# Score sums in two buffers, decays in one, and a new order in SyncE's line of transfers

### What does this kernel compute?

```python
for t in range(S):
    state = alpha[:, :, t, :, None] * state + einsum('bhd,bhe->bhde', k[:, :, t], v[:, :, t])
    y[:, :, t] = einsum('bhd,bhde->bhe', q[:, :, t], state)
x = y.transpose(0, 2, 1, 3).reshape(3072, 384)
h = x @ w_in1                       # 384 -> 2048
g = h if h >= 1 else 0 if h <= -1 else (h + 1)**2 / 4
x = g @ w_out1                      # 2048 -> 384
h = x @ w_in2
out = (h * clip(h + 3, 0, 6) / 6) @ w_out2
```

### Which lines change?

`sS` becomes two tiles, used in turn by even and odd units, so the first sum of a unit waits for the transfers of the unit two before it and not of the last one. `ba` becomes one tile, so a unit's decays are loaded only when those of the unit before have been used. In SyncE's line the sums (`write_S`, eight transfers) and the next decays (four) go ahead of the key ends (`write_e`) in all units but the first, where only the decays do. In the opening the tokens of the attention (`load_tm`) go ahead of weight groups 3 to 7, whose splits into high and low parts move partly from unit -1 into unit 0. GpSimd's `from_chunk` is one slot earlier in unit -1. The renaming of `sS`, `ba` and their semaphores elsewhere is left out below.

```diff
-        ba = [sb("ba0", [P, 2, ROWS, D]), sb("ba1", [P, 2, ROWS, D])]
+        ba = sb("ba", [P, 2, ROWS, D])
         prod = sb("prod", [P, 2, ROWS, D])
-        sS = sb("sS", [P, GROUPS * (SUB * ROWS + SUB)])
+        sS = [sb("sS0", [P, GROUPS * (SUB * ROWS + SUB)]), sb("sS1", [P, GROUPS * (SUB * ROWS + SUB)])]
...
-        sS6 = sS[:, :].rearrange("p (g x) -> p g x", g=GROUPS)
-        sSh = sS[:, :].rearrange("p (h x) -> p h x", h=2)
+        sS6 = [x[:, :].rearrange("p (g x) -> p g x", g=GROUPS) for x in sS]
+        sSh = [x[:, :].rearrange("p (h x) -> p h x", h=2) for x in sS]
...
-        W_SPLIT = {(-2, 11): 0, (-2, 12): 1, (-2, 13): 2, (-1, 13): 3, (-1, 14): 4, (0, 5): 5, (0, 8): 6, (0, 11): 7}
+        W_SPLIT = {(-2, 11): 0, (-2, 12): 1, (-2, 13): 2, (0, 1): 3, (0, 3): 4, (0, 5): 5, (0, 8): 6, (0, 11): 7}
...
-                        src = sSh[i:P:4, h, 0:ROWS * ROWS].rearrange("p (j i) -> p j i", j=ROWS)
+                        src = sSh[b % 2][i:P:4, h, 0:ROWS * ROWS].rearrange("p (j i) -> p j i", j=ROWS)
...
-                if b >= 2:
-                    sp.wait_ge(s_qt, 3 * (b - 1))
-                    sp.wait_ge(s_kh, 5 * (b - 1))
-                    sp.wait_ge(s_dpad, b - 1)
-                if b < UNITS:
-                    raw(sp, ba[b % 2], alpha, b, s_ra[b % 2])
+                sp.wait_ge(s_qt, 3 * b)
+                sp.wait_ge(s_kh, 5 * b)
+                sp.wait_ge(s_dpad, b)
+                raw(sp, ba, alpha, b, s_ra)
...
                 if unit_ok(a):
                     load_kS(n + 1)
                     load_tm(n + 1)
-                    next_q(b + 1)
+                    if u == -1:
+                        load_w(sp, 3)
+                        load_w(sp, 4)
+                    if u == 0:
+                        load_w(sp, 6)
+                    if u > 0:
+                        next_q(b + 1)
                     load_kS(n + 2)
-                    gap(a)
-                    load_S(n + 2)
-                    load_v(n + 2)
-                    load_tm(n + 2)
-                    if b + 1 < UNITS - 1:
+                    if u == -1:
+                        load_v(n + 2)
+                        load_tm(n + 2)
+                        load_w(sp, 5)
+                        load_S(n + 2)
+                        gap(a)
+                    else:
+                        gap(a)
+                        load_S(n + 2)
+                        load_v(n + 2)
+                        load_tm(n + 2)
+                    if u == 0:
+                        load_w(sp, 7)
+                    if u > 0 and b + 1 < UNITS - 1:
                         next_k(b + 1)
                     load_kS(n + 3)
                     load_S(n + 3)
                     load_v(n + 3)
                     load_tm(n + 3)
-                    next_alpha(b + 1)
+                    if u <= 0:
+                        next_q(b + 1)
+                        next_k(b + 1)
                 if unit_ok(b):
                     n = PAIRS * b
                     if b:
                         load_v(n)
                     write_k(b)
                     write_q(b)
+                    if unit_ok(b + 1):
+                        next_alpha(b + 1)
+                    if b:
+                        write_S(b)
                     write_e(b)
                     load_kS(n)
                     load_tm(n)
                     if b + 1 == UNITS - 1:
                         next_k(b + 1)
-                    write_S(b)
+                    if b == 0:
+                        write_S(b)
                     load_S(n)
                     if b:
                         load_v(n + 1)
                     load_S(n + 1)
-                for j in {-2: (3, 4, 5), -1: (6, 7)}.get(u, ()):
-                    load_w(sp, j)
...
-            raw(sp, ba[0], alpha, 0, s_ra[0], (2, 3))
+            raw(sp, ba, alpha, 0, s_ra, (2, 3))
             sp.wait_ge(s_pzero, 1)
             for p in range(PAIRS):
                 sp.dma_start(d_p[:, p], pT[0:R, 0]).then_inc(s_dzero, 16)
             next_q(1)
             next_k(1)
-            next_alpha(1)
             for u in range(-2, UNITS - 1):
...
                 dve.wait_ge(s_prod, ROWS * b + i + 1)
-                if i == 0 and b:
-                    dve.wait_ge(s_So, 128 * b)
+                if i == 0 and b >= 2:
+                    dve.wait_ge(s_So, 128 * (b - 1))
                 nc.vector.reduce_sum(sums, of, axis=AX.X).then_inc(s_red, 1)
             def block_ends(b):
...
         def _(pool):
             def decay_keys(b, i):
                 if i == 1:
-                    pool.wait_ge(s_ra[b % 2], 64 * (b // 2 + 1))
+                    pool.wait_ge(s_ra, 64 * (b + 1))
                 else:
                     pool.wait_ge(s_kh, 5 * b + i - 1)
                 pool.wait_ge(s_prod, ROWS * b + i)
-                by = ba6[b % 2][:, :, i:i + 1, :].to_broadcast([P, GROUPS, i, D])
+                by = ba6[:, :, i:i + 1, :].to_broadcast([P, GROUPS, i, D])
                 nc.gpsimd.tensor_tensor(bk6[b][:, :, 0:i, :], bk6[b][:, :, 0:i, :], by, ALU.mult).then_inc(s_kh, 1)
...
             def slot(u, s):
                 a, b = u + 1, u + 2
                 k, part = place(s)
-                if unit_ok(a) and part == 0:
+                if a == 0:
+                    if s == 0:
+                        from_chunk(0)
+                    if part == 2 and k + 1 < PAIRS:
+                        from_chunk(k + 1)
+                elif unit_ok(a) and part == 0:
                     from_chunk(PAIRS * a + k)
                 for b, i in rows_at(u, s):
```

More of the change, by code:

```diff
@@ L151, in gated_attention_ffn @@
         staged = x_mid[:, 0:5].rearrange("p u c t -> p (u c t)")
-        ring = [ba[0][:, :, :, :].rearrange("p h r d -> p (h r d)")[:, j * DM:(j + 1) * DM] for j in range(3)] + \
+        ring = [ba[:, :, :, :].rearrange("p h r d -> p (h r d)")[:, j * DM:(j + 1) * DM] for j in range(3)] + \
                [prod[:, :, :, :].rearrange("p h r d -> p (h r d)")[:, j * DM:(j + 1) * DM] for j in range(3)]
@@ L158, in groups @@
             return t.rearrange("p h (g r) d -> p (h g) r d", r=SUB)
-        bq6, bk6, ba6 = [groups(x) for x in bq], [groups(x) for x in bk], [groups(x[:, :, :, :]) for x in ba]
+        bq6, bk6, ba6 = [groups(x) for x in bq], [groups(x) for x in bk], groups(ba[:, :, :, :])
         prod6 = groups(prod[:, :, :, :])
-        sS6 = sS[:, :].rearrange("p (g x) -> p g x", g=GROUPS)
-        sSh = sS[:, :].rearrange("p (h x) -> p h x", h=2)
+        sS6 = [x[:, :].rearrange("p (g x) -> p g x", g=GROUPS) for x in sS]
+        sSh = [x[:, :].rearrange("p (h x) -> p h x", h=2) for x in sS]
         d_q = nc.dram_tensor("d_q", [2, PAIRS, U, D], F32, kind="Internal")
@@ L170, in gated_attention_ffn @@
         s_pzero, s_ident, s_i2, s_const, s_dzero = (sem(x) for x in ("s_pzero", "s_ident", "s_i2", "s_const", "s_dzero"))
-        s_rq, s_rk, s_ra = ([sem(f"{x}{j}") for j in range(2)] for x in ("s_rq", "s_rk", "s_ra"))
+        s_rq, s_rk = [sem("s_rq0"), sem("s_rq1")], [sem("s_rk0"), sem("s_rk1")]
+        s_ra = sem("s_ra")
         s_prod, s_red = sem("s_prod"), sem("s_red")
@@ L743, in _ @@
             raw(act, bq[0], q, 0, s_rq[0])
-            raw(act, ba[0], alpha, 0, s_ra[0], (0, 1))
+            raw(act, ba, alpha, 0, s_ra, (0, 1))
             load_v0(0)
@@ L788, in row @@
                     keys, each = bk6[b][:, :, 0:i + 1, :], bq6[b % 2][:, :, i:i + 1, :].to_broadcast([P, GROUPS, i + 1, D])
-                    of, sums = prod6[:, :, 0:i + 1, :], sS6[:, :, i:i + ROWS * i + 1:ROWS]
+                    of, sums = prod6[:, :, 0:i + 1, :], sS6[b % 2][:, :, i:i + ROWS * i + 1:ROWS]
                 else:
@@ L792, in row @@
                     keys, each = bk[b][:, :, 0:j, :], bq[b % 2][:, :, i:i + 1, :].to_broadcast([P, 2, j, D])
-                    of, sums = prod[:, :, 0:j, :], sSh[:, :, i:i + ROWS * (j - 1) + 1:ROWS]
+                    of, sums = prod[:, :, 0:j, :], sSh[b % 2][:, :, i:i + ROWS * (j - 1) + 1:ROWS]
                 nc.vector.tensor_tensor(of, keys, each, ALU.mult).then_inc(s_prod, 1)
                 dve.wait_ge(s_prod, ROWS * b + i + 1)
-                if i == 0 and b:
-                    dve.wait_ge(s_So, 128 * b)
+                if i == 0 and b >= 2:
+                    dve.wait_ge(s_So, 128 * (b - 1))
                 nc.vector.reduce_sum(sums, of, axis=AX.X).then_inc(s_red, 1)
@@ L933, in _ @@
             nc.vector.memset(tm[:, :, :, :, :], 0.0)
-            nc.vector.memset(sS[:, :], 0.0)
+            for half in sS:
+                nc.vector.memset(half[:, :], 0.0)
             nc.vector.memset(kd[:, :], 0.0)
@@ L989, in run_decays @@
                     pool.wait_ge(s_cum, 3 * b + i - 1)
-                nc.gpsimd.tensor_tensor(ba6[b % 2][:, :, i, :], ba6[b % 2][:, :, i, :], ba6[b % 2][:, :, i - 1, :], ALU.mult).then_inc(s_cum, 1)
```

(13 more changed lines are left out.)

### Where does the old version spend its time?

One profiled execution on the slowest core, in us unless ns is written; L12 is line 12 of the kernel. 1 busy time (PEld: TensorE's weight loads), 2 busy tenths in 40 slices (PEclk: granted clock), 3 DMA queues, 4 the chain that ended last, 5 costly groups with the idle time before them and its releaser, 6 DMA issues.

```text
span 1100.8 us, 24100 instructions
## 1 busy us (share of the span) xinstructions
PE 958.7 (87%) x9864; PEld 931.0 (85%) x9864; DVE 592.6 (54%) x1176; ACT 438.4 (40%) x849; POOL 254.6 (23%) x296
## 2 busy tenths in 40 slices
PE   0124788699797897999999999999999999999998
PEld 0124788599697796999999999999999999999998
DVE  6647669476674674674874447633333333333332
ACT  0101445255344344455455555433333333333333
POOL 4442614412412412412330024301101010101000
PEclk9999989799899799899999999999999999999999
DMA  9474653244243244244324404100000000000000
GB/s 230 107 148 101 160 114 105 43 106 123 57 107 94 56 106 110 47 116 98 63 83 70 93 9 129 52 1 22 1 22 5 18 23 1 22 1 23 1 22 22
DMA packets 164910, 74.62 MB, mean 68 GB/s; under 512 B 132864, under 2 KB 150976, under 8 KB 164800
## 3 DMA queue, kind: packets, MB, share of 16 engines
q1 hardware_dynamic: 161296, 69.54, 26.6%
q10 hardware_dynamic: 3504, 3.54, 1.6%
HBM read 51.12 MB, written 20.74 MB: 65 GB/s over the span
## 4 chain that ended last, share of the span: by engine, by line
PE 71%; DVE 8%; issue 6%; SPq 5%; DMA 5%; POOL 4%; ACT 1%; ACTq 0%; DVEq 0%; POOLq 0%
PE h_ps L572 11%; PE acc_ps L572 11%; PE h_ps L573 11%; PE h_ps L574 11%; PE acc_ps L573 10%; PE acc_ps L574 10%; SPq L301 3%; DMA d_e<-prod 2%; PE at_ps L479 2%; PE at_ps L514 2%; DVE prod L794 2%; DVE prod L820 1%; DVE sS L798 1%; DMA d_p<-sS 1%; PE at_ps L460 1%
## 5 line engine op out<-in xcount | busy, mean ns | idle before, releaser
L918 DVE SCALAR_TENSOR_TENSOR h_ps<-g,h_ps 128x384 f32<-128x384 f32 x256 | 143.6, 561 | 292.8 <-ACT g L715 179.1
L638 ACT ACTIVATE g_hi<-h_ps 128x384 fp32r<-128x384 f32 x256 | 125.8, 491 | 189.5 <-DVE h_ps L918 189.5
L572 PE MATMUL h_ps<-x_hi,wa_hi 128*128 128x384 f32 x384 | 136.0, 354 | 37.9 <-POOL x_lo L1052 37.9
L715 ACT ACTIVATE g<-h_ps,half_bias 128x384 f32<-128x384 f32 x128 | 74.5, 582 | 170.2 <-PE h_ps L574 170.1
L572 PE MATMUL acc_ps<-g_hi,wb_hi 128*128 128x384 f32 x384 | 137.6, 358 | 2.6 <-DVE wb_lo L875 1.4
L573 PE MATMUL acc_ps<-g_lo,wb_hi 128*128 128x384 f32 x384 | 131.5, 342 | 0.0
L573 PE MATMUL h_ps<-x_lo,wa_hi 128*128 128x384 f32 x384 | 131.5, 342 | 0.0
L574 PE MATMUL acc_ps<-g_hi,wb_lo 128*128 128x384 f32 x384 | 131.5, 342 | 0.0
L574 PE MATMUL h_ps<-x_hi,wa_lo 128*128 128x384 f32 x384 | 131.2, 342 | 0.0
L574 PE MATMUL acc_ps<-wa_hi,g_lo 128*128 128x384 f32 x384 | 128.3, 334 | 0.0
L572 PE MATMUL h_ps<-x_hi,wb_hi 128*128 128x384 f32 x384 | 128.3, 334 | 0.0
(11 more groups left out here) (129 smaller groups left out, 1732.1 us busy)
## 6 DMA issues: line engine op xcount, KB each, us to landing
pT<-d_p SPq DMA_DIRECT2D x32, 168.0 KB, 2.9
x_mid<-in_k SPq DMA_DIRECT2D x32, 144.0 KB, 3.3
d_k<-x_mid SPq DMA_DIRECT2D x16, 288.0 KB, 2.5
d_e<-prod SPq DMA_DIRECT2D x16, 288.0 KB, 3.1
kS<-d_e SPq DMA_DIRECT2D x64, 72.0 KB, 2.5
tm<-d_q SPq DMA_DIRECT2D x64, 72.0 KB, 2.5
tm<-d_k SPq DMA_DIRECT2D x64, 72.0 KB, 2.5
ba<-in_alpha SPq DMA_DIRECT2D x30, 144.0 KB, 3.1
```

What stands on the lines that cost most here:

```text
L572: nc.tensor.matmul(out_ap, hi_l, hi_r, start=start, stop=False, skip_group_check=True)
L638: return nc.scalar.activation(dst, src, ACT.Copy, **kw)
L715: nc.scalar.activation(g[:, s % 2, :], h_ps[:, s % HBANKS, 0:U], ACT.Relu, bias=half_bias[:, 1:2], scale=1.0).then_inc(s_sq, 1)
L918: nc.vector.scalar_tensor_tensor(full, g[:, s % 2, :], ops[0], full, ops[1], ops[2]).then_inc(s_g, 1)
```

### What were the times without the change?

| | |
|---|---|
| median of three runs | 1098.16 us |
| the profiled execution | 1102.61 us, span 1100.8 us |
| TensorE busy | 958.7 us, 87% |
| VectorE busy | 592.6 us, 54% |
| ScalarE busy | 438.4 us, 40% |
| GpSimd busy | 254.6 us, 23% |
| mean granted TensorE clock | 0.975 of full |

### What happened to the run time?

Change in run time: -2.6%.

The changed kernel takes 1070.55 us, the median of four runs (1070.31 to 1072.18); the kernel before took 1099.93 us in the four runs beside it (1097.37 to 1101.97). The ratio is 0.9737, with a 95% interval of 0.971 to 0.9765: 2.6% or some 29 us less. The profiled execution has a span of 1070.4 us, against 1100.8 us before.

The account below looks back on a forecast made before the run. It took the first layer's first units to be bound by a chain through the sums, not TensorE's work. Units 24 us, clock 4 us and opening 10 us sum to 38 us, giving 1060 us, range 1038 to 1082 us.

Parts of the forecast that it names:

- the main mechanism: First layer's early units: with two homes a unit's first sum waits only for the product before it; chain moves up 7 to 9 us.
- the clock: First layer's early units: clock was 0.94, 6% of 77.7 us is 4.7 us; 1 us a unit counted as returned, 4 us.
- Three steady units: First layer: of a mean TensorE wait of 9.5 us some 2 stay, so three units give 7 us each.
- Unit 0 gives 3 us: First layer's unit 0: the keys' last decay lies only one slot ahead of the key ends, so 3 us counted there.
- The prediction's rival: Sums and decays hold key ends up over 10 us; waits grow 3 us each, opening 7; about 1117 us; slower: chance 0.08.
- Tokens ahead of weights: Opening: TensorE waited 15.6 us for tokens; about 12 us returned, less some 2 us for decays ahead of first key ends: 10.
- TensorE's own work: The rest of the kernel, bound by TensorE's own work, was expected not to change.

### Why was the prediction right, and where its terms were off?

The prediction was faster by 38 us, 1060 us; measured were 1070.55 us, inside its range of 1038 to 1082, with 29 us gained. The direction and the main mechanism were right; the sizes were partly off. By stages of the traces, the opening gave 12.6 us where the prediction had 10, unit 0 lost 3.75 where it had a gain of 3, units 1 to 3 gave 19.1 where it had 21, and 2.45 us came in units 4 to 7, while the clock, put at 4 us, shows little. The miss is above all in unit 0, through two weight splits that moved there without a term and key ends that stood behind the sums.

The main cause of the gain: the first sum of a unit no longer waits until the sums of the unit before have landed in DRAM. VectorE stood 31.6 us in four such waits, and through the decays behind it TensorE stood 37.9 us for the last input chunk; after the change the first wait is gone and the second is 19.0 us. With one home for the sums and the sums sent behind the key ends again, all else as changed, VectorE waits 31.0 us, TensorE 40.4 us, and the kernel takes 1088.88 us: these two parts give 18.3 of the 29 us. Either of them would have done. With the second home undone alone the time stays at 1071.13 us; with the sums alone put back behind the key ends it falls to 1058.75 us. The prediction put the whole gain down to the second home and counted the sums' earlier place as a cost only; that this place alone takes the wait away too, it did not see.

Point by point:

- *Three steady units give 7 us each, 21 us.* They gave 5.0, 7.35 and 6.75 us, 19.1 us. The step behind it was partly off. The key ends were expected to land 1 to 3 us later; at the end of unit 1 they landed 6.9 us after they were ready (256.24 to 263.16 us), against 2.8 us at the same place before, so 4.1 us later. It cost little: VectorE waited only 0.4 us for them, since its first row stood behind the activation of the first layer anyway. Some 2 us of each of TensorE's waits were expected to stay; 3.1 us stayed. They are not the transfers' doing: with the key ends sent first they stay, though the first row then runs with no wait at all. At the end of unit 1 what remains is the path from the second row, at 265.89 us, through two decays and the chunk to 270.0 us.
- *Unit 0 gives 3 us, since its last decay lies only one slot ahead of the key ends.* This is the step that failed. The key ends were ready at 179.05 us and were issued at 187.87 us, 8.8 us later, behind four decay and eight sum transfers, so the wait at the end of unit 0 fell only from 10.4 to 9.6 us. With the sums behind the key ends that wait is 4.5 us. The same delay early in unit 0 made TensorE wait 7.1 us for reloaded keys, where it had waited 5.8 us before the change and waits 2.9 us with the key ends first. Together the order costs the changed kernel 11.8 us. The prediction's rival, key ends held up behind the sums, was therefore real, but smaller than the gain beside it. The unit as a whole became 3.75 us longer, for weight splits that the sum does not hold (next point): by the traces it took 92.4 us before, 96.15 us after, and 88.1 us with these splits back in unit -1.
- *Tokens ahead of weights give about 12 us, less 2 us since decays go ahead of the first key ends: 10 us.* The loads' order alone is worth 10.1 us (1063.98 against 1074.09 us, with the splits of groups 3 and 4 in unit -1 in both kernels), and the first key ends landed 2.5 us later (48.3 for 45.8 us). Two things had no term. The diff also moves these two splits into unit 0, where one of them stood 2.95 us long between two rows on VectorE; that costs 6.6 us (1063.98 us with the splits back, 1070.55 with them moved). And with loads and splits where they were the first layer still starts 4.6 us earlier than before the change, so other edits shortened the opening too. That these two partly cancel is luck.
- *The clock returns 4 us, 1 us in each of four units.* The mean granted clock of units 1 to 3 rose from 0.93 to 0.94 up to 0.97 to 0.98, but little time came of it: of the 19.1 us of these units 18.3 are the shorter waits at their ends (8.0, 10.9 and 8.7 us, now 3.1 each), and TensorE's busy time in them fell by 1.0 us (206.98 to 205.99 us). The 2.45 us of units 4 to 7 came at a mean clock of 0.99 before and after. So the term was too large as far as the rows show; no run isolates it.
- *TensorE's own work does not change.* It did not: the second layer takes 405.6 us before and after.

Left open: with one home and the sums behind the key ends the kernel still is 10.5 us faster than before (1088.88 against 1099.37 us). By its trace the opening became 12.7 us shorter, unit 0 4.9 us longer, and the units after it 3.0 us shorter. The loads and splits account for 3.5 us by the medians, as measured in the changed kernel. The rest points to the earlier multiplication of the queries on GpSimd, since TensorE's wait of 5.5 us for it is gone; but no run separates that from the later loads of queries and keys and the single home of the decays.

### What carries over to other kernels?

When a wait on a transfer can be removed by a second buffer or by sending that transfer earlier, try each alone: here both did the same, and the earlier send cost 11.8 us that the buffer does not, because it put eight transfers ahead of the one that came to be waited for next. In one engine's line of transfers, price what is put ahead at its issue time, and do so in the unit with the least slack, not in the mean one. Work that is moved out of a bound opening should go where nothing waits behind it: put back at the end of unit -1, the two splits did not make the first layer start later (101.1 us), and between the rows of unit 0 they cost 6.6 us.

### What did the runs show of the hardware?

Issuing set the price of the sums more than moving them. Before the change eight transfers of 18 KB took 5.32 us to issue, some 0.66 us each, while one landed 2.2 us after its issue in the median (DMA issues of the kernel before: transfer, KB each, median us to landing):

```profile
d_p<-sS SPq DMA_DIRECT2D x64, 18.0 KB, 2.2
```

The Trainium skill (DMA: Bandwidth & Descriptors, section Issuing engines are not separate DMA queues) says that the time on the sequencer to start a DMA is usually small relative to the DMA itself. For one of these transfers the trace does not contradict it, with 0.66 of 2.2 us. For the series it is otherwise: the issues followed one another, 5.32 us in all, and the last transfer landed 2.06 us after its own issue began. In the changed kernel the key ends stood behind 6.03 and 6.29 us of such issuing at the ends of units 1 and 0.

The time from issue to landing of the key ends, 288 KB each, varied from 2.3 to 4.4 us in the changed kernel. It was 4.8 us from the start of the issues to the next one released in one unit, and 3.1 us in another, both behind the sums. That the sums in flight slow them down is therefore not shown.
